# Around the expert slots: a fixed row for slot 0, clears on SyncE's queue, filler products, nested branches, a bank for the last slot

## What was changed

- Slot 0's rows come from row 0 of `x_sorted`, with no look-up; ScalarE waits for the slot table only ahead of slot 1's fetch.
- The clears behind the experts' rows are plain DMAs issued by SyncE, with the row read from a table, instead of indirect DMAs by GpSimd. The last pair's tail is stored by SyncE and ScalarE, one head each, and its normalise comes ahead of route group 3's steps.
- GpSimd waits for the slot table ahead of expert 1's split.
- TensorE does 26 products of 512 columns after the last ranking, into a bank that nothing reads.
- TensorE transposes slot 0's rows after its table loads. The last slot's number is loaded ahead of the slots.
- The slots that may or may not exist (18 to 24) are nested branches instead of a loop with a branch in it.
- The last slot's second product has bank 7 to itself, waits for each half of `hT_lo` separately, and waits for no copy of y. ScalarE stores the last y after its first two late splits.

```diff
-            with eng.Fori(MIN_SLOTS, SLOTS - 1) as i:
-                with eng.If(i < end - 1):
-                    body(i, True)
-            with eng.If(end > SLOTS):
-                body(SLOTS - 1, False)
+            def rest(i):
+                with eng.If(end > i + 1):
+                    body(i, i + 1 < SLOTS)
+                    if i + 1 < SLOTS:
+                        rest(i + 1)
+
+            rest(MIN_SLOTS)
...
             sp.wait_ge(x_ready, UNITS * PAIRS)
-            store_tail(PAIRS - 1)
+            store_tail(sp, PAIRS - 1, (0,))
+
+            sp.wait_ge(route_const, 8)
+            sp.dma_start(x_sorted[EXPERTS * CAP:EXPERTS * CAP + 2 * P, :].rearrange("(i p) n -> p i n", p=P),
+                         zero_row[:, :].rearrange("p (o n) -> p o n", o=1).to_broadcast([P, 2, XC])).then_inc(zeroed[2], 16)
+            sp.wait_ge(zero_ready, 1)
+            for e in range(EXPERTS):
+                row = sp.value_load(zero_at[0:1, e:e + 1], min_val=0, max_val=EXPERTS * CAP)
+                sp.dma_start(x_sorted[ds(row, P), :], zero_row[:, :]).then_inc(zeroed[min(e, 2)], 16)
...
-            pool.wait_ge(route_const, 8)
-            pool.wait_ge(zero_ready, 1)
-            for e in range(EXPERTS):
-                pool.indirect_dma_start(x_sorted, IndirectOffsetOnAxis(ap=zero_pos[:, e:e + 1], axis=0),
-                                        zero_row[:, :], None).then_inc(zeroed[min(e, 2)], 16)
-            pool.dma_start(x_sorted[EXPERTS * CAP:EXPERTS * CAP + 2 * P, :].rearrange("(i p) n -> p i n", p=P),
-                           zero_row[:, :].rearrange("p (o n) -> p o n", o=1).to_broadcast([P, 2, XC])).then_inc(zeroed[2], 16)
+            pool.wait_ge(table_ready, 1)
             split_pieces(1, 1, 0, PIECES)
-
-            pool.wait_ge(table_ready, 1)
...
             rank(3)
             rank(4)
+            pe.wait_ge(piece_lo, PIECES)
+            for _ in range(WARM):
+                mm(bank[:, M_BANK, :], ring[:, 0, 0:P], ring[:, 0, 0:D], True, True)
...
+                if static(i):
+                    turn_slot(0)
                 pe.wait_ge(piece_lo, e * PIECES + DC)
                 pe.wait_ge(xs_lo, i + 1)
                 first(half_at, 0)
...
             pe.wait_ge(table_ready, 1)
-            turn_slot(0)
-            for_slots(pe, slot)
             last_slot = pe.value_load(slot_count[0:1, 1:2], min_val=MIN_SLOTS - 1, max_val=SLOTS - 1)
             e_last, half_last = expert_of(last_slot)
-            second_first(last_slot, e_last, half_last)
-            second(half_last, range(FC - 2, FC)).then_inc(slots_done, 1)
+            for_slots(pe, slot)
+            pe.wait_ge(piece_lo, e_last * PIECES + PIECES)
+            pe.wait_ge(hT_lo_ready, last_slot * 2 + 1)
+            second(half_last, range(4), LAST_BANK)
+            pe.wait_ge(hT_lo_ready, last_slot * 2 + 2)
+            second(half_last, range(4, FC), LAST_BANK).then_inc(slots_done, 1)
...
-            act.wait_ge(table_ready, 1)
+            act.wait_ge(x_ready, UNITS * PAIRS)
+            store_tail(act, PAIRS - 1, (1,))
             act.wait_ge(scattered, 16 * TT)
             act.wait_ge(zeroed[0], 16)
-            row = act.value_load(slot_row[0:1, 0:1], min_val=0, max_val=EXPERTS * CAP)
-            act.dma_start(x_row[:, :], x_sorted[ds(row, P), :]).then_inc(xs_in, 16)
+            act.dma_start(x_row[:, :], x_sorted[0:P, :]).then_inc(xs_in, 16)
             split_slot(0)
...
             act.wait_ge(zeroed[1], 16)
+            act.wait_ge(table_ready, 1)
             load_slot(1)
...
+            last_slot = act.value_load(slot_count[0:1, 1:2], min_val=MIN_SLOTS - 1, max_val=SLOTS - 1)
             end = for_slots(act, slot)
-            store_y(act.value_load(slot_count[0:1, 1:2], min_val=MIN_SLOTS - 1, max_val=SLOTS - 1))
             act.wait_ge(xs_in, end * 16 + 16)
...
             act.wait_ge(slots_done, end)
             late_hi_parts(0, 2)
+            store_y(last_slot)
             group(0, 0, True)
...
             normalise(PAIRS - 1, UNITS - 2)
+            normalise(PAIRS - 1, UNITS - 1)
             for k in range(7):
                 route_step(3, k)
-            normalise(PAIRS - 1, UNITS - 1)
             route_step(3, 10)
...
-            V.tensor_scalar(zero_pos[:, :], total, iota_p[:, 0:1], None, ALU.add).then_inc(zero_ready, 1)
+            V.tensor_copy(zero_at[:, :], total[0:1, :]).then_inc(zero_ready, 1)
...
-            def copy_y(i):
+            def copy_y(i, b=5):
...
-                V.tensor_copy(y_row[:, 0:D], bank[:, 5, :]).then_inc(y_ready, 1)
+                V.tensor_copy(y_row[:, 0:D], bank[:, b, :]).then_inc(y_ready, 1)
...
             split_slot(0)
+            last_slot = dve.value_load(slot_count[0:1, 1:2], min_val=MIN_SLOTS - 1, max_val=SLOTS - 1)
             for_slots(dve, slot)
-            copy_y(dve.value_load(slot_count[0:1, 1:2], min_val=MIN_SLOTS - 1, max_val=SLOTS - 1))
+            copy_y(last_slot, LAST_BANK)
```

More of the change, by code:

```diff
@@ L64 @@
 LAST = 3
+WARM = 26
 GN = GT * P
@@ L122, in build @@
         slot_count = at("slot_count", [1, 2], I32)
-        zero_pos = at("zero_pos", [P, EXPERTS], U32)
+        zero_at = at("zero_at", [1, EXPERTS], I32)
         alpha_col = at("alpha_col", [P, F2C])
@@ L166, in build @@
         iota_int = at("iota_int", [P, TABLE], I32)
-        iota_pint = at("iota_pint", [P, 1], I32)
-        iota_p = at("iota_p", [P, 1])
         iota_e = at("iota_e", [P, EXPERTS])
@@ L226, in build @@
         XT_BANK, XT_FIRST = (6, 7, 5), (6, 7, 6)
+        LAST_BANK = 7
         const_ready = sem("const_ready")
@@ L443, in spread_k, with store_tail @@
                                   k_both[head, :, :].bitcast(F32)).then_inc(spread_in[par], 16)
+        def store_tail(eng, n, heads):
+            t, at_p = TAIL_TILES[n // 8], TAIL * (n // 4 % 2)
+            for h in heads:
+                at_x = t * XC + n % 4 * TURNED + h * (TURNED // 2)
+                eng.dma_start(X[at_p:at_p + TAIL, at_x:at_x + TURNED // 2],
+                              x_tail_sb[h * TAIL:(h + 1) * TAIL, :]).then_inc(tail_stored, 16)
         block = ctx.enter_context(nc.Block())
@@ L462, in load_v @@
                              view[:, MAIN * P:SEQ, :].rearrange("h r d -> r h d")).then_inc(v_in[par], 16)
[L464 to L469, removed]
             load_q(sp, 1, 1)
@@ L498, in body @@
                     sp.wait_ge(x_ready, UNITS * n)
-                    store_tail(n - 1)
+                    store_tail(sp, n - 1, (0, 1))
             for n in range(PAIRS):
@@ L554, in _ @@
             nc.gpsimd.iota(iota_int[:, :], pattern=[[1, TABLE]], base=0, channel_multiplier=0)
-            nc.gpsimd.iota(iota_pint[:, :], pattern=[[1, 1]], base=0, channel_multiplier=1)
             x_meta = X[:, :].rearrange("p (t n) -> p t n", n=XC)[:, :, XL + EXPERTS].bitcast(I32)
@@ L900, in turn_h, with second @@
                 last.then_inc(h_turned, 1)
-            def second(half_at, cs):
+            def second(half_at, cs, b=None):
+                b = Y_BANK if b is None else b
                 for c in cs:
@@ L905, in second @@
                     for x, w in ((hT_hi, col), (hT_hi, WHALF + col), (hT_lo, col)):
-                        last = mm(bank[:, Y_BANK, :], x[:, c, :], flat[:, ds(half_at + w, D)],
+                        last = mm(bank[:, b, :], x[:, c, :], flat[:, ds(half_at + w, D)],
                                   c == 0 and x is hT_hi and w == col, c == FC - 1 and x is hT_lo)
@@ L1457, in constants @@
                 V.memset(iota_k[:, 0:1], -1.0)
-                V.tensor_copy(iota_p[:, :], iota_pint[:, :])
                 V.tensor_scalar(base_e[:, :], iota_int[:, 0:EXPERTS], float(CAP), None, ALU.mult)
```

## What the kernel has to compute

```python
# attention: q, k, v of 4 x 8 heads x 576 x 64
scores = q @ k.T / sqrt(64)
scores = where(scores >= scores.max(-1) - tau, scores, -1e9)
attn = softmax(scores)                        # with 1e-9 on the sum
x = (attn @ v) as 2304 tokens x 512
# layer 1: each token goes to one of 8 experts
logits = normed(x) @ normed(expert_emb).T / moe_tau
expert = argmax(logits); gate = softmax(logits)[expert]
x = gate * (relu(x @ w1[expert]) @ w2[expert])   # 512 -> 1024 -> 512
# layer 2: dense, 512 -> 2048 -> 512
h = x @ w_in
out = (max(h, 0) + alpha * min(h, 0)) @ w_out
```

## The kernel as it stood

| | before |
|---|---|
| median of 3 runs | 1078.11 us (1077.34 to 1079.53) |
| profiled execution, its own time | 1076.72 us |
| its span | 1075.0 us |
| TensorE products busy | 1014.5 us, 94% |
| TensorE weight loads busy | 890.3 us, 83% |
| VectorE busy | 532.3 us, 50% |
| ScalarE busy | 382.6 us, 36% |
| GpSimd busy | 346.1 us, 32% |
| granted TensorE clock, mean | 0.986 |

### Its profile

How to read it: one execution, slowest core, us unless ns; L and a number is a source line. 1 busy time by engine, 2 the same in 40 slices (tenths; PEclk the granted TensorE clock), 3 DMA queues, 4 the chain that set the end, 5 groups by cost and what they waited for, 6 DMA issues and landing times.

```text
span 1075.0 us, 19435 instructions
## 1 busy us (share of the span) xinstructions
PE 1014.5 (94%) x6493; PEld 890.3 (83%) x6494; DVE 532.3 (50%) x1206; ACT 382.6 (36%) x812; POOL 346.1 (32%) x453
## 2 busy tenths in 40 slices
PE   6999999999999569999999997999999999999997
PEld 5888888888888558888888886999999899999996
DVE  5687887788887611222111214654444444434442
ACT  4566666666665322322232322221121111211211
POOL 2133334312112399799957272001010010100101
PEclk9999999999999879999999999999999999999999
DMA  6466677657644266546555345100001000000000
GB/s 170 113 147 140 151 187 188 165 148 193 146 104 120 86 220 199 199 160 201 197 174 161 118 151 167 53 1 30 30 31 30 1 29 29 29 0 0 30 1 29
DMA packets 102858, 116.30 MB, mean 108 GB/s; under 512 B 70269, under 2 KB 70301, under 8 KB 102277
## 3 DMA queue, kind: packets, MB, share of 16 engines
q1 hardware_dynamic: 86884, 84.49, 29.1%
q0 software_dynamic: 4928, 17.23, 4.5%
q10 hardware_dynamic: 10976, 13.67, 4.0%
HBM read 68.53 MB, written 18.82 MB: 81 GB/s over the span
## 4 chain that ended last, share of the span: by engine, by line
PE 64%; DVE 2%; issue 1%; ACT 1%; DMA 1%; POOL 1%; ACTq 0%; POOLq 0%; DVEq 0%
PE bank L679 60%; PE bank L682 3%; POOL x_sorted L613 0%; DMA x_row<-x_sorted 0%; ACT exps L1038 0%; DVE probs L1272 0%; DMA x_sorted<-zero_row,zero_pos 0%; DVE neg_max L1261 0%; DVE ring L1563 0%; DVE xT_lo L1523 0%; DVE X L1304 0%; DVE y_row L1532 0%; POOLq L84 0%; ACT xT_hi L1117 0%; ACT ring L1196 0%
## 5 line engine op out<-in xcount | busy, mean ns | idle before, releaser
L679 PE MATMUL bank<-x_hi,ring 128*128 128x384 f32 x768 | 211.9, 339 | 3.1 <-DVE act L1621 3.1
L679 PE MATMUL bank<-ring,g_hi 128*128 128x512 f32 x576 | 179.1, 392 | 0.0
L1204 ACT ACTIVATE g_hi<-act 128x384 fp32r<-128x384 f32 x96 | 50.4, 525 | 304.0 <-DVE act L1621 301.5
L574 POOL TENSOR_TENSOR ring<-stage,ring 128x2048 fp32r<-128x2048 f32 x32 | 147.2, 4599 | 4.7
L679 PEld LDWEIGHTS bank<-x_hi,ring 128*128 128x128 f32 x768 | 141.2, 189 | 6.9 <-DVE act L1621 3.4
L1038 ACT ACTIVATE exps<-bank,neg_max 128x576 f32<-128x576 f32 x144 | 102.1, 741 | 111.3 <-DVE neg_max L1261 111.3
L1618 DVE TENSOR_SCALAR neg<-bank,alpha_col 128x384 f32<-128x384 f32 x96 | 59.1, 616 | 145.4 <-PE bank L679 145.4
L679 PE MATMUL bank<-x_lo,ring 128*128 128x384 f32 x384 | 129.5, 337 | 0.0
L679 PEld LDWEIGHTS bank<-ring,g_hi 128*128 128x128 f32 x576 | 106.8, 188 | 18.7 <-DVE g_lo L1569 0.3
L1272 DVE SCALAR_TENSOR_TENSOR probs<-bank,thresh,exps 128x576 f32<-128x576 f32 x144 | 112.5, 814 | 14.5 <-ACT exps L1038 9.6
L679 PE MATMUL bank<-k_st,q_st 128*128 128x288 f32 (+5 forms) x696 | 112.6, 311 | 4.8 <-DVE probs L1272 3.4
(11 more groups left out here) (183 smaller groups left out, 1422.4 us busy)
## 6 DMA issues: line engine op xcount, KB each, us to landing
stage<-in_moe_w SPq DMA_DIRECT2D x32, 1024.0 KB, 5.3
k_st<-k_both SPq DMA_DIRECT2D x60, 288.0 KB, 4.8
x_row<-x_sorted ACTq DMA_DIRECT2D x23, 296.0 KB, 3.2
y_sorted<-y_row ACTq DMA_DIRECT2D x21, 256.5 KB, 2.6
q_st<-q_hi SPq DMA_DIRECT2D x30, 160.0 KB, 3.0
q_st<-q_lo SPq DMA_DIRECT2D x30, 160.0 KB, 3.3
qraw<-in_q SPq DMA_DIRECT2D x16, 256.0 KB, 3.2
vraw<-in_v SPq DMA_DIRECT2D x16, 256.0 KB, 4.8
```

The lines of the kernel that those rows point to most:

```text
L574: nc.gpsimd.tensor_tensor(lo, src, hi.bitcast(F32), ALU.subtract).then_inc(piece_lo, 2)
L679: return nc.tensor.matmul(dst, lhsT, rhs, start=start, stop=stop)
L1204: nc.scalar.activation(g_hi[f % 3][:, :], act2[f % 2][:, :], ACT.Copy).then_inc(g_hi_ready, 1)
```

## Forecast, written ahead of the run

TensorE was taken to bound the time, apart from two gaps around the expert slots. 2.5 us from the first and 4.5 us from the second sum to 7 us, less half a microsecond for overlaps: 1071.5 us, range 1068.5 to 1075.5.

## Timing with the edit

The kernel now needs 0.5% less time.

| | before | after |
|---|---|---|
| median | 1077.7 us (20 runs, 1074.28 to 1083.32) | 1073.53 us (20 runs, 1065.89 to 1077.36) |
| ratio to before | | 0.995, 95% interval 0.9934 to 0.9967 |
| profiled execution, its own time | 1076.72 us | 1075.22 us |
| its span | 1075.0 us | 1073.5 us |
| TensorE products busy | 1014.5 us | 1023.0 us |

The medians lie 4.2 us apart. The two traces show only 1.5 us of that: the execution profiled before was one of the faster ones of its kernel, the one profiled after one of the slower. TensorE is busy for 8.5 us more; the fillers alone are 8.7 us.

A forecast was written before the change was run, and what follows sets the result against it.

The forecast's parts named there:

- first gap: TensorE's idle time ahead of slot 0, waiting for its rows; the change was to gain 2.5 us net there.
- second gap: TensorE's stop behind the last slots, 646.88 to 649.25 us, until the output bank is copied; chain to gain 4.5 us.
- code fetched at the far jump out of them: Leaving the nested branches: cold code eats the second gap's gain; with the clock failure 1081 us, slower at 0.05.
- a clock that does not rise: Fillers ahead of slot 0: all 26 at half clock last 11 us, slot 0 about 4 us later; slower at 0.05.
- The rows should arrive about 1.5 us sooner.: Slot 0's fetch: the lookup's 1.2 us go, the moved normalise delays scatters about 0.8 us; rows about 1.5 us sooner.
- Worth 1.9 us: Slot 0's 24 products: fillers lift TensorE's clock beforehand, 7.76 us against 5.87 us at full clock, gaining 1.9 us.
- They take back about 1.5 us: Ahead of slot 0's transposes: four table loads of some 0.3 to 0.6 us each, costing about 1.5 us.
- It should lose 0.4 us instead of 2.4.: Last slot's second product: own bank and four chunks needing only hT_lo's first half cut TensorE's loss to 0.4 us.
- The whole chain to the first activation moves up by 4.5 us.: Behind the last slot: shorter TensorE pause and ScalarE's late split directly after the last product, 4.5 us earlier.
- GpSimd's earlier start: GpSimd's split ahead of the slots: starts about 8 us earlier but waits for slots later, worth nothing.

## Afterwards

### Why the prediction was right, and where its steps were not

The forecast was 1071.5 us, in a range of 1068.5 to 1075.5; the kernel took 1073.53 us, 0.5% below before. Direction and range held. Five steps of the sum did not, and one cost was left out of it.

**The main cause.** What gained is the last slot's new tail: it gives that slot's second product a bank of its own and lets ScalarE split the late weights (the dense layer's second matrix) before it stores the last y. With the tail as before and all else changed the kernel took 1079.19 us, with the new tail 1073.53 us, and the intervals of their ratios to the kernel before lie apart (0.9991 to 1.0033, and 0.9934 to 0.9967). Timed beside the old tail, the changed kernel with only one weight load issued later took 1073.59 us (0.9933 to 0.9979); in a second set of runs the changed kernel's interval, 0.9952 to 1.0, just reaches that of the old tail. The rest is known only loosely. With the first gap's part of the change alone, that is with the old tail and a loop in place of the nested branches, the kernel took 1076.49 us against 1077.82 us for the kernel before timed beside it, with an interval that reaches up to no gain. With the new tail and the loop it took 1074.9 and 1074.14 us, another 1.6 to 2.4 us less. The changed kernel took 1073.53 and 1075.53 us in two sets of runs, and this difference of 2.0 us is as large as the parts. The traces show less than the times: from the start of the last ranking to the end of the dense layer's first 126 products it took 318.3 us before and 318.0 and 317.4 us in two traces of the changed kernel, so where the whole 4.2 us come from stays open.

**The branches were left out of the sum.** The second gap was to give 4.5 us; by the times above about half of that came. The sum put nothing on the nested branches. The forecast named code fetched at the far jump out of them only as one half of how the kernel could end slower, beside a clock that does not rise; the clock rose, but the branches cost time all the same. Between its stop, after the six products behind a slot's last transposes, and the last of the last slot's 24 products TensorE stood for 5.4 us in one trace of the changed kernel and for 3.8 us in another, against 2.4 us before and 0.31 us with the loop and the same tail (two traces). A part, 2.0 and 1.7 us, lies ahead of the first product; the rest is a stall after 6 of the products, 3.43 and 2.08 us, in which TensorE waits for no data. With the loop in place of the branches the stall was gone in all three traces of such kernels, and there was none before the change; with the branches but the old tail it was there with 2.99 us.

That this is the fetch of the code that the jump out of the branches leads to is argued, not shown. What is shown is that no engine or data transfer releases the stall, that it comes in five of the six traces of kernels with the branches and in none of the three with the loop, that its place was the same in two traces of one build and changed in other builds (26 products fewer ahead of it: no stall; 7 more: 4.81 us, ahead of the first product instead of behind the sixth; one trace each), that it was 1.23 us when a 1 MB load of weights was issued later, and that transfers of the instruction queues lie right there: three between 644 and 650 us in the changed kernel, the last of them between 649 and 650 us, inside the stall, and none from 643 to 652 us with the loop. Such a transfer also lies between 648 and 649 us before the change, where no stall followed. The Trainium skill, "Runtime: NRT & Kernel Launch", section "Instruction fetch mechanics", says that code is fetched in order in blocks by the engine's own queue, and that a taken branch to a block not yet held has to wait for a transfer. By that rule the traces' stalls, none to 4.81 us long, fit a jump over the four bodies of slots that are not used.

Taking the branches away does not bring the time back by itself, since the landing of the store of y then ends last (below). The shortest ways from the stop to the end of the dense layer's first 126 products, 39.3 and 39.7 us, were seen in two kernels with branches, where the stall was absent or 1.23 us and nobody waited for that store; it took 43.2 and 41.6 us in the changed kernel, 40.9 and 42.0 us with the loop and 42.4 us before.

That the forecast was within 2 us of the time is in part luck: the cost of the branches, missing from the sum, met a term of 1.5 us for table loads that cost nothing and a gain of 1.4 us in the dense layer that the sum did not have (both below).

**"The rows should arrive about 1.5 us sooner."** Slot 0's transposes, which wait for them, began 0.6 us sooner, counted from the last products of the attention (18.5 us before, 17.9 us after). Scattering began 1.3 us later and not 0.8: beside the moved normalise, the four products of the ranking took 1.07 us instead of 0.65 in this trace, at 1.2 GHz behind 2.75 us of idle time (in the second trace of the same kernel they took 0.65 us behind the same idle time). And the last scatter, beside SyncE's clears, took 3.6 us from issue to landing in the four traces whose chain shows it, where 2.8 us had been read for a clear. The Trainium skill, "DMA: Bandwidth & Descriptors", section "Issuing engines are not separate DMA queues", states that transfers issued by different engines run on the same 16 DMA engines and interleave. The trace agrees: the DMA share rose from 0.64 to 0.77 in the stretch from 370 to 380 us.

**"Worth 1.9 us" for the clock in slot 0.** The fillers raised the clock, but in the 1.75 us ahead of slot 0's first product, in which ScalarE and VectorE split the rows and TensorE had no work, it fell again: 7.42 us against 7.76, and in a second trace of the same kernel 8.38 us. With 7 more fillers in that pause the products took 5.85 us; even then slot 1 began only 0.7 us earlier, as its rows landed 5.2 us after their fetch. The full 1.9 us were not to be had, since the fetch of slot 1 was next in line.

**"They take back about 1.5 us"** for the table loads. They took back nothing: the loads ran while the last fillers were still being worked off (from 378.1 us), and the transposes waited for the rows, at 381.29 us. This miss was to the good, and with the two before it the first gap's net, counted from the last products of the attention, came out at 1.5 us instead of 2.5 in one trace and at 0.9 us in another.

**"It should lose 0.4 us instead of 2.4."** For the new bank and the early chunks themselves this held: with the loop in place of the branches TensorE lost 0.31 us. With the branches it lost 2.0 us ahead of the first product, although the half of hT_lo that the first four chunks need was there 0.3 us before the stop, and then 3.43 us in the stall. What TensorE's queue did in the first of these pauses the trace does not show. The clock held over both pauses (granted 1.00 until 653 us) and then fell to 0.50 from 654 to 657 us, so the 18 products behind the stall took 6.01 us against 4.47 us where the stall was short.

**"The whole chain to the first activation moves up by 4.5 us."** It moved 2.3 us the other way with the branches, and 0.7 us in the second trace. With the loop it moved up by 1.5 us at most, and here the step failed in another way: VectorE copies y ahead of the late splits, and that copy waits for the previous y's store, whose small second part (4.5 KB) landed 6.3 and 6.8 us after its issue. This could have been read before the change, in VectorE's waits from 640 to 680 us (who waited, for what, total, times, longest), where the same landing and not the last product is named:

```profile
DVE y_row L1531 <- DMA y_sorted<-x_sorted: 6.5, 1, 6.5
```

**What was left out.** TensorE's pause ahead of the dense layer's third block shrank from 3.12 to 0.54 us, since ScalarE's late splits now follow the last product at once and the last product itself came later. The clock did not fall, and 126 products took 25.39 us instead of 26.82. The prediction had no term for that 1.4 us. It is also why loop and branches, 3.8 us apart at the first activation, are 2.3 us apart at the group's end in one pair of traces and 0.5 us the other way in the second, and cannot be told apart in the timed runs.

GpSimd's earlier start was rightly taken to be worth nothing: from slot 1 on TensorE ran without a pause in both kernels, at 12.5 us a slot.

### What to carry to other kernels

Leaving nested branches over slots that are not run cost TensorE 1.7 us and more here, at the moment when it was on the critical path; a loop with its exit close by cost 0.31 us. Put a term for it into the sum. When a pause is taken away, look at once for the transfer that would end it next: here the previous store, already visible before the change as idle time of VectorE, and the next fetch each took back part of the gain. Fillers lost their clock in the next pause; without them the kernel took 1073.29 us (6 runs), no more than with them, and with 7 more of them right up against the work it took 1075.52 us, so no gain from fillers shows in the times. The stall was also gone in the trace without fillers, and the two effects were not separated.

### What the runs showed of the hardware

- The same build stood for 3.43 us in one execution and 2.08 us in another, after the same product. With 26 products fewer far ahead there was no stall, with 7 more it was 4.81 us long and six products further forward, in one trace each. The pause ahead of these products was 1.70 to 2.01 us in four traces with nested branches and 0.31 us in two with a loop.
- TensorE at 2.4 GHz was at 1.2 GHz again after an idle stretch of 1.75 us ahead of slot 0 (products of 512 columns at 0.43 us spacing instead of 0.23), and it was not after a stretch of 0.54 us ahead of the dense layer. The length of the pause alone does not decide. Before the change it kept 2.4 GHz over 2.38 us behind the last slots, where it had worked without a pause for 250 us; in the kernel without fillers, at the same place and after the same work, a pause of 1.84 us was followed by a granted clock of 0.96 for a microsecond and then 0.50. Ahead of the ranking the clock was 0.50 in one trace of the changed kernel and 1.00 in the other, after the same 2.75 us of idle time.
- A store of 256 KB issued 1.7 us behind a 1 MB load on another queue landed after 5.1 us, where the median of that store is 2.6 us; one of 4.5 KB issued 0.6 us later landed after 6.3 us, where its median is 3.1 us.
- The code ahead of the gaps, untouched but for its very end, varied more than the effects sought: the last ranking began between 365.3 and 372.3 us in ten traces.
